# Leaky activation of the second MoE split between ScalarE and VectorE, with both engines' orders changed

## What was changed

ScalarE now computes both sides of the leaky function: `neg = relu(-h)` and `relu(h)`, from PSUM (c11) or from the sums in place; VectorE joins them in one operation, `neg * (-alpha) + relu(h)`, where it had two. `minus_alpha` is computed once. TensorE's p1 of block 1 and p6 of the later blocks wait for ScalarE's two passes over c11 in place of VectorE's. The orders of both engines change.

```diff
+            act.wait_ge(alpha_in, 16)
+            nc.scalar.activation(minus_alpha[:, :], alpha_c[:, :], ACT.Copy, scale=-1.0).then_inc(alpha_ok, 1)
...
+            def sides(b, j, name):
+                n = g_count(b, j, name)
+                if name == "c11":
+                    act.wait_ge(prod_ok, prod_count(b, j, "p2"))
+                    if n > 4:
+                        act.wait_ge(glo_ok, n - 4)
+                    h, dst = psum[:, block_bank(j, "p2"), 0:HALF], g11
+                else:
+                    act.wait_ge(comb_ok, comb_count(b, j, name))
+                    h = dst = {"c12": c12, "c21": c21, "c22": c22}[name]
+                if n > 2:
+                    act.wait_ge(gf_ok, n - 2)
+                nc.scalar.activation(neg[:, n % 2, :], h, ACT.Relu, scale=-1.0)
+                nc.scalar.activation(dst, h, ACT.Relu).then_inc(side_ok, 1)
...
                 for j in range(1, BLOCKS):          # ScalarE
+                    sides(b, j - 1, "c22")
                     keep(b, j, "p1")
+                    sides(b, j - 1, "c21")
                     keep(b, j, "p5")
-                    if j == 1:
-                        round_g(b, 0, "c12")
-                    else:
-                        round_w2_out(b, j)
                     round_g(b, j - 1, "c22")
                     round_g(b, j - 1, "c21")
-                    if j == 1:
-                        round_w2_out(b, j)
+                    sides(b, j, "c11")
+                    round_w2_out(b, j)
+                    round_g(b, j, "c11")
                     if j + 1 < BLOCKS:
                         round_quarters(b, j + 1)
                         round_sums(b, j + 1)
-                    round_g(b, j, "c11")
+                    sides(b, j, "c12")
                     round_g(b, j, "c12")
...
             def leaky(b, j, name):                  # VectorE
-                nc.vector.tensor_scalar(neg[:, n % 2, :], h, 0.0, alpha_c[:, f:f + 1], ALU.min,
-                                        ALU.mult).then_inc(neg_ok, 1)
-                dve.wait_ge(neg_ok, n)
-                nc.vector.scalar_tensor_tensor(dst, h, 0.0, neg[:, n % 2, :], ALU.max, ALU.add).then_inc(gf_ok, 1)
+                dve.wait_ge(side_ok, n)
+                nc.vector.scalar_tensor_tensor(tile, neg[:, n % 2, :], minus_alpha[:, f:f + 1], tile, ALU.mult,
+                                               ALU.add).then_inc(gf_ok, 1)
...
                 for j in range(1, BLOCKS):          # VectorE
-                    if j > 1:
-                        leaky(b, j, "c11")
-                        g_low(b, j - 1, "c22")
-                        g_low(b, j - 1, "c21")
-                        if j + 1 < BLOCKS:
-                            quarters_low(b, j + 1)
-                            sums_low(b, j + 1)
-                        g_low(b, j, "c11")
+                    leaky(b, j - 1, "c22")
+                    leaky(b, j - 1, "c21")
+                    g_low(b, j - 1, "c22")
+                    g_low(b, j - 1, "c21")
+                    leaky(b, j, "c11")
+                    g_low(b, j, "c11")
+                    if j + 1 < BLOCKS:
+                        quarters_low(b, j + 1)
                     upper_sum(b, j)
                     result_12(b, j)
+                    if j + 1 < BLOCKS:
+                        sums_low(b, j + 1)
+                    leaky(b, j, "c12")
+                    lower_sum(b, j)
...
-                        pe.wait_ge(gf_ok, g_made(b, 0, "c11"))      # p1 of block 1
+                        pe.wait_ge(side_ok, g_count(b, 0, "c11"))
...
-                    pe.wait_ge(gf_ok, g_made(b, j, "c11"))          # p6, j > 0
+                    pe.wait_ge(side_ok, g_count(b, j, "c11"))
```

More of the change, by code:

```diff
@@ L89 @@
 G_ORDER = [(j, name) for j in range(BLOCKS) for name in ("c11", "c12", "c22", "c21")]
-G_MADE = G_ORDER[0:2] + [G_ORDER[4]] + G_ORDER[2:4] + G_ORDER[5:]
 def product_order(j):
@@ L170, in moe_attention_kernel @@
         alpha_c = sb("alpha_c", [P, F2])
+        minus_alpha = sb("minus_alpha", [P, F2])
         psum = ctx.enter_context(nc.psum_tensor("psum", [P, 8, 512], fp32))
@@ L342, in moe_attention_kernel @@
         out_ok = sem("out_ok")
-        neg_ok = sem("neg_ok")
+        alpha_ok = sem("alpha_ok")
+        side_ok = sem("side_ok")
         gf_ok = sem("gf_ok")
@@ L387, in g_count @@
             return 4 * BLOCKS * b + G_ORDER.index((j, name)) + 1
-        def g_made(b, j, name):
-            return 4 * BLOCKS * b + G_MADE.index((j, name)) + 1
         def x2_count(b, part, k):
@@ L1162, in keep @@
                                      ACT.Copy).then_inc(keep_ok, 1)
+            def sides(b, j, name):
[12 more added lines that the diff above has]
+                nc.scalar.activation(dst, h, ACT.Relu).then_inc(side_ok, 1)
             def round_g(b, j, name):
-                act.wait_ge(gf_ok, g_made(b, j, name))
+                act.wait_ge(gf_ok, g_count(b, j, name))
                 if j > 1 and name == "c11":
@@ L1235, in _ @@
                 x2_sum(b, 1, "t4")
+                sides(b, 0, "c11")
                 round_quarters(b, 1)
+                round_g(b, 0, "c11")
                 round_sums(b, 1)
-                round_g(b, 0, "c11")
+                sides(b, 0, "c12")
+                round_g(b, 0, "c12")
                 for j in range(1, BLOCKS):
+                    sides(b, j - 1, "c22")
                     keep(b, j, "p1")
+                    sides(b, j - 1, "c21")
                     keep(b, j, "p5")
-                    if j == 1:
-                        round_g(b, 0, "c12")
-                    else:
-                        round_w2_out(b, j)
                     round_g(b, j - 1, "c22")
                     round_g(b, j - 1, "c21")
-                    if j == 1:
-                        round_w2_out(b, j)
+                    sides(b, j, "c11")
+                    round_w2_out(b, j)
+                    round_g(b, j, "c11")
                     if j + 1 < BLOCKS:
@@ L1252, in _ @@
                         round_sums(b, j + 1)
-                    round_g(b, j, "c11")
+                    sides(b, j, "c12")
                     round_g(b, j, "c12")
+                sides(b, BLOCKS - 1, "c22")
+                sides(b, BLOCKS - 1, "c21")
                 round_g(b, BLOCKS - 1, "c22")
@@ L1434, in _ @@
             dve.wait_ge(xlo_ok, X_DONE)
-            dve.wait_ge(alpha_in, 16)
+            dve.wait_ge(alpha_ok, 1)
             def first_gate(b, f):
@@ L1608, in leaky @@
             def leaky(b, j, name):
[L1609 to L1615, removed]
+                n = g_count(b, j, name)
+                dve.wait_ge(side_ok, n)
+                tile = {"c11": g11, "c12": c12, "c21": c21, "c22": c22}[name]
                 f = 2 * j + int(name[1]) - 1
-                nc.vector.tensor_scalar(neg[:, n % 2, :], h, 0.0, alpha_c[:, f:f + 1], ALU.min,
-                                        ALU.mult).then_inc(neg_ok, 1)
-                dve.wait_ge(neg_ok, n)
-                nc.vector.scalar_tensor_tensor(dst, h, 0.0, neg[:, n % 2, :], ALU.max, ALU.add).then_inc(gf_ok, 1)
+                nc.vector.scalar_tensor_tensor(tile, neg[:, n % 2, :], minus_alpha[:, f:f + 1], tile, ALU.mult,
+                                               ALU.add).then_inc(gf_ok, 1)
             def g_low(b, j, name):
@@ L1674, in _ @@
                 x2_lower(b, 1)
+                upper_sum(b, 0)
                 leaky(b, 0, "c11")
-                upper_sum(b, 0)
+                result_12(b, 0)
                 quarters_low(b, 1)
-                result_12(b, 0)
+                g_low(b, 0, "c11")
                 sums_low(b, 1)
                 lower_sum(b, 0)
-                g_low(b, 0, "c11")
+                leaky(b, 0, "c12")
                 result_21(b, 0)
                 result_22(b, 0)
-                leaky(b, 0, "c12")
@@ L1686, in _ @@
-                leaky(b, 1, "c11")
                 g_low(b, 0, "c12")
[L1688 to L1691, removed]
                 for j in range(1, BLOCKS):
-                    if j > 1:
-                        leaky(b, j, "c11")
-                        g_low(b, j - 1, "c22")
-                        g_low(b, j - 1, "c21")
-                        if j + 1 < BLOCKS:
-                            quarters_low(b, j + 1)
-                            sums_low(b, j + 1)
-                        g_low(b, j, "c11")
+                    leaky(b, j - 1, "c22")
@@ L1716, in _ @@
-                    if j > 1:
+                        result_22(b, j)
+                        g_low(b, j, "c12")
+                    else:
+                        result_22(b, j)
+                        g_low(b, j, "c12")
                         result_21(b, j)
-                    leaky(b, j, "c21")
+                leaky(b, BLOCKS - 1, "c22")
+                leaky(b, BLOCKS - 1, "c21")
                 g_low(b, BLOCKS - 1, "c22")
```

## The program it belongs to

```python
def _moe2_ref(x, w_in, w_out, alpha):      # x 1536x512, w_in 512x2048, w_out 2048x512
    h = x @ w_in
    g = np.maximum(h, 0.0) + alpha * np.minimum(h, 0.0)   # alpha: one value per column of h, 0 to 0.3
    return (g @ w_out).astype(np.float32)
```

## Where the time went without the edit

| | |
|---|---|
| median of 3 runs (lowest, highest) | 810.99 us (809.52, 810.99) |
| profiled execution | 809.74 us |
| its span | 807.9 us |
| PE busy, whole span | 785.2 us (97%) |
| DVE, ACT, POOL busy, whole span | 619.8, 455.2, 377.1 us |
| PE busy, 465 to 480 us and 480 to 530 us (second MoE, b = 0) | 15.00 of 15.00, 50.00 of 50.00 us |
| PE busy, 685 to 700 us and 700 to 715 us (second MoE, b = 1) | 14.96 and 13.69 of 15.00 us |
| DVE busy, 685 to 700 us and 700 to 715 us | 14.47 and 14.38 of 15.00 us |
| PE, DVE and ACT busy, 730 to 795 us | 64.62, 48.42 and 20.77 of 65.00 us |
| one ScalarE pass over 128x384 from PSUM (L1161, mean) | 492 ns |
| granted TensorE clock (share of full speed) | 1.00 in all these stretches |

### Profiler output for the unedited kernel

The page is one execution under the profiler, slowest core; times in us unless marked ns, Lnnn a source line. Parts: engine busy times, 40 slices in busy tenths (PEclk is TensorE's granted clock), DMA queues, the critical chain, the costliest instruction groups (busy, mean ns, idle before and its releaser), DMA issues.

```text
span 807.9 us, 12660 instructions
## 1 busy us (share of the span) xinstructions
PE 785.2 (97%) x4460; PEld 732.5 (91%) x4460; DVE 619.8 (77%) x1066; ACT 455.2 (56%) x888; POOL 377.1 (47%) x330
## 2 busy tenths in 40 slices
PE   6999999999998999999999999999999999999998
PEld 6899999999977999999988888899999999888886
DVE  5999999999998888731499778659787028988764
ACT  3888888888887567642353342246676225522331
POOL 3342342342407866763544342186775545434320
PEclk9999999999999999999999999999999999999999
DMA  7954654653501022322403113041212232131102
GB/s 174 214 121 111 142 119 109 141 119 90 121 4 53 1 80 64 88 60 61 121 29 104 53 55 120 11 131 52 80 53 71 74 92 80 53 102 55 53 27 79
DMA packets 98751, 67.89 MB, mean 84 GB/s; under 512 B 31640, under 2 KB 86936, under 8 KB 98688
## 3 DMA queue, kind: packets, MB, share of 16 engines
q1 hardware_dynamic: 97056, 66.67, 31.6%
q10 hardware_dynamic: 1568, 0.39, 0.3%
q0 software_dynamic: 64, 0.00, 0.0%
HBM read 45.10 MB, written 3.15 MB: 60 GB/s over the span
## 4 chain that ended last, share of the span: by engine, by line
PE 77%; DVE 11%; ACT 7%; POOL 2%; issue 2%; DMA 1%; DVEq 0%; POOLq 0%; ACTq 0%
PE psum L1854 18%; PE psum L1855 18%; PE psum L1856 18%; PE psum L1750 9%; PE psum L1832 6%; ACT prob L944 3%; PE psum L1811 3%; PE psum L1808 3%; ACT pt_hi L918 2%; DVE g_lo L1627 1%; DVE t_lo L1520 1%; DVE in_lo L1570 1%; DVE xs L1352 1%; DVE ut_lo L1476 1%; POOL xs L765 1%
## 5 line engine op out<-in xcount | busy, mean ns | idle before, releaser
L1279 DVE TENSOR_TENSOR pt_lo<-psum,pt_hi 128x384 fp32r<-128x384 f32 x192 | 97.3, 547 | 10.7 <-ACT pt_hi L918 9.5
L918 ACT ACTIVATE pt_hi<-psum 128x384 fp32r<-128x384 f32 x192 | 84.0, 489 | 33.5 <-PE psum L1750 30.8
L944 ACT ACTIVATE prob<-psum,rbias 128x768 f32<-128x768 f32 x96 | 96.0, 999 | 6.1 <-DVE rbias L1294 6.1
L1286 DVE TENSOR_REDUCE negmax<-psum 128x1 f32<-128x768 f32 x96 | 91.0, 947 | 0.2 <-PE psum L1811 0.2
L1750 PE MATMUL psum<-ident,prob 128*128 128x128 f32 x576 | 82.7, 280 | 8.4 <-ACT prob L944 8.3
L1750 PEld LDWEIGHTS psum<-ident,prob 128*128 128x128 f32 x576 | 63.7, 141 | 22.8 <-ACT prob L944 18.5
L1854 PE MATMUL psum<-w_hi,g_hi 128*128 128x512 f32 x192 | 76.0, 396 | 0.1
L1855 PE MATMUL psum<-w_lo,g_hi 128*128 128x512 f32 x192 | 76.0, 396 | 0.0
L1856 PE MATMUL psum<-w_hi,g_lo 128*128 128x512 f32 x192 | 75.9, 395 | 0.0
L848 POOL TENSOR_TENSOR w_lo<-w_out_raw,w_hi 128x512 fp32r<-128x512 f32 x32 | 43.1, 1370 | 68.9 <-ACT w_hi L1152 68.9
L837 POOL TENSOR_TENSOR w_lo<-w_raw,w_hi 128x1024 fp32r<-128x1024 f32 x18 | 43.5, 2419 | 62.0 <-ACT w_hi L969 62.0
(11 more groups left out here) (217 smaller groups left out, 2348.9 us busy)
## 6 DMA issues: line engine op xcount, KB each, us to landing
w_out_raw<-moe_w_out SPq DMA_DIRECT2D x32, 256.0 KB, 2.9
w_raw<-moe_w_in SPq DMA_DIRECT2D x32, 256.0 KB, 3.8
w_raw<-moe_w_gate SPq DMA_DIRECT2D x24, 256.0 KB, 3.2
w_raw<-moe_w_val SPq DMA_DIRECT2D x24, 256.0 KB, 3.3
w_raw<-moe_w_out SPq DMA_DIRECT2D x32, 192.0 KB, 2.7
ka<-tk_hi SPq DMA_DIRECT2D x30, 192.0 KB
raw_k<-k SPq DMA_DIRECT2D x16, 192.0 KB, 3.3
raw_v<-v SPq DMA_DIRECT2D x8, 384.0 KB, 3.3
```

What stands on the lines that cost most here:

```text
L918: nc.scalar.activation(pt_hi[:, at // GROUP % 2, 3 * hf:3 * hf + 3, t_cols(t)], u.rearrange("p (k n) -> p k n", k=3), ACT.Copy).then_inc(h ...
L944: nc.scalar.activation(prob[:, g % 2, :].rearrange("p (h n) -> p h n", h=2), psum[:, s0:s0 + 2, 0:HALF], ACT.Exp, bias=rbias[:, u, 0:1], s ...
L1279: nc.vector.tensor_tensor(pt_lo[part], u.rearrange("p (k n) -> p k n", k=3), pt_hi[part].bitcast(fp32), ALU.subtract).then_inc(lo_ok, 1)
L1286: nc.vector.tensor_reduce(negmax[:, u, 0:1], psum[:, s0:s0 + 2, 0:HALF], AX.XY, ALU.max, negate=True).then_inc(max_ok, 1)
```

## Forecast, written ahead of the run

TensorE was taken to bound the second MoE, so only its waits could be won: 2 x 1.3 us less some 0.8 us left over, 1.8 us. 811.0 - 1.8 = 809.2 us, between 806.8 and 812.5 us.

## Timing with the edit

The kernel now needs 0.59% more time.

The kernel became slower: 814.7 us (median of 6 runs, 814.48 to 815.82) against 810.25 us (807.47 to 811.12) for the kernel before, a ratio of 1.0059 with a 95% interval of 1.0046 to 1.0073, or 3.7 to 5.9 us. The profiled execution took 815.39 us.

The account below looks back on a forecast made before the run.

Parts of the forecast that it names:

- TensorE sets the time, and only its waits can be won: Second MoE: TensorE busy without a gap, no matmul removed; the sizeable waits are two of 1.3 us, one per pass.
- One of two leaky operations leaves VectorE: VectorE, second MoE: 0.42 us of 0.98 us goes, 64 times, some 27 us in all, nearly all off the path.
- The 1.31 us wait of block 2: TensorE's p7 waits for u2 behind low quarters and low sums; low sums moved behind bring u2 forward by up to 1.22 us.
- the low quarters ahead of u2 in block 1: Counter-effect in block 1: low quarters wait for ScalarE's new passes and stand ahead of u2; no separate size given.
- I expect most of the two waits to go: Second MoE, one VectorE-sum wait per pass: 2 x 1.3 us less some 0.8 us left over, 1.8 us in all.
- The way to slower: w_lo slows low quarters to 1.80 us; p7 waits 0.4 us in 14 blocks, about 815 us; slower by over 0.2%: 0.22.
- The slack: Ahead of p7 in each block: u2 is due only about half a microsecond after it was ready before.

## Looking back

### Why the prediction was wrong

The forecast was 809.2 us, 0.22% less than the 811.0 us it started from; measured were 814.7 us, 0.59% more than before. The main cause of the slowdown is one place in VectorE's new order: the low quarters of the next block (the low parts of its weight quarters) stand ahead of the sum u2 that TensorE's p7 waits for. With these two changed round alone, the changed kernel fell from 814.7 to 811.1 us. The second cause is the new order around blocks 0 and 1: with it put back too, the late matmul starts of a pass lose 1.5 and not 3.0 us. The third is not in any engine's order: the 64-byte tile minus_alpha shifts every tile allocated behind it, and in the traces the down stage (the last product of the first MoE, whose code is unchanged) takes 50.7 and not 50.0 us, 1.4 us in two passes. The time of the changed kernel does not show the third: with that tile moved behind all others it took 814.5 us (812.5 to 815.2) against 814.7 us.

- **TensorE sets the time, and only its waits can be won: right for the second MoE in the main.** It lost 3.6 us there with the same matmuls, 2.6 us of it by waits and gaps. But "busy without a gap" was read from busy times, and these hide short gaps: by matmul starts the second MoE of the kernel before lost 1.7 and 2.2 us a pass beside the wait of block 2. And the pace of the matmuls themselves changed: the down stage lost 1.4 us without a wait.
- **One of two leaky operations leaves VectorE, some 27 us, nearly all off the path: right.** VectorE's busy time fell by 23 us while the kernel became slower.
- **The 1.31 us wait of block 2 goes: right, and given back elsewhere.** It is gone in both passes. But the same order put the low quarters ahead of u2 in block 1, and p7 now waits there. The prediction named this and gave it no price; by matmul starts it is 0.55 us a pass.
- **"I expect most of the two waits to go", with 0.8 us left over: the step that failed.** It took 0.8 us for all that the new orders could cost. By matmul starts they cost, a pass, 0.55 us at p7 of block 1, 5 x 0.26 us at p7 of blocks 2 to 6, and 0.8, 0.6 and 1.3 us at p1, p5 and p2 of block 1, 4.5 us in all. Even with the wait of block 2 gone, and some short gaps of the kernel before with it, all late starts of a pass lost 4.8 us, where they had lost 3.3 and 3.8: 2.6 us more in two passes, where the prediction had 1.8 us less. The costs of p1, p5 and p2 stand where VectorE's and ScalarE's lists around blocks 0 and 1 were changed: c12 and low c11 ahead of low quarters and low sums, and both sides of c22 ahead of the copy of p1. The diff shows these moves, and the prediction did not walk through them. With them put back as well, with the tiles at their old addresses and u2 ahead of the low quarters, the kernel took 805.9 us.
- **The way to slower, that w_lo moves onto the low quarters and p7 waits in each block, 815 us: this is what happened, and its chance was set too low.** The first instruction of the low quarters took 1.78 us beside w_lo. A wait cost 0.26 us and not 0.4, and it came in 10 blocks and not in 14; the last block of a pass has no next quarters, and block 1 has a wait of its own size. That 815 us agrees with 814.7 is partly luck, as the other two causes were not in it.
- **The slack, the time from u2 being ready to p7 starting in the kernel before, was put at about half a microsecond: right.** It was 0.46 us in one later block (742.87 to 743.33 us). Against it the new order set low quarters slowed by 1.1 us, so p7 had to be expected late in every block, and this way should have had the larger chance.

That the slow low quarters come from GpSimd working at the same time is what the traces show: 1.78 us beside w_lo, 0.69 us with w2_out rounded earlier and 0.68 us with u2 first, while u2 and c12 take 1.15 us together with w_lo running beside the first of them and 1.13 us behind it. The low quarters have both inputs in SBUF, and u2 has one of its two in PSUM. The Trainium skill, "SBUF — State Buffer", section "Who interferes with whom", has this as a rule: an instruction of VectorE with two SBUF inputs contends with a GpSimd instruction that reads SBUF, and one with at most one SBUF input, outside VectorE's 2-port modes, does not. The trace agrees, 1.78 against 0.68 us for the low quarters and no change for u2. But it was not enough to remove this contention: with w_lo moved away from the low quarters by rounding w2_out earlier, the kernel still took 813.8 us, since the delay went over to the low parts of c22 and c21 (1.34 and 1.64 us) and from there through ScalarE to the low quarters.

What stays open: why the shifted addresses slow the matmuls of the down stage. Unused 64 bytes alone do it (50.8 against 50.0 us in each down stage, and 811.7 against 810.0 us for the kernel before, ratio 1.0021 with an interval of 1.0012 to 1.0030), but which of its tiles matters was not tried. Between the changed kernel (814.7 us) and the one with all put back but the split (805.9 us) lie 9 us; the traces give 7.6 us to the second MoE and 1.4 us to the down stage. How the 7.6 us divide was isolated on the chip only for the place of u2 (3.7 us in the traces). The rest lies with the orders around blocks 0 and 1 (2.9 us by the late starts), and with what the second MoE itself gains from the old addresses: 0.3 to 0.4 us a pass in the trace of the changed kernel with minus_alpha last, and nothing in sum where the kernel before got the pad. A split with the order of the kernel before throughout was not tried, and neither was that order change without the split.

### What to carry to other kernels

Where one engine is busy without a gap, relief of another was worth nothing here (23 us less on VectorE, and a slower kernel), and every place in the other engines' orders is a deadline: for each result that the full engine waits for, list what stands ahead of it in the new order on all engines, the first and second block included, and take the durations that instructions have beside the other engines' work (1.78 and not 0.68 us here). Put what the full engine waits for ahead of work for the next block. And put a new small tile behind the others, or try the old kernel with a pad of the same size, before a small difference is explained by the change.

### What the runs showed of the hardware that was not expected

- 64 bytes more in front of the tiles made the down stage, whose code and data are the same, 0.77 us longer out of 50.0 us in both passes (176 against 174 ns from matmul to matmul), and the kernel with nothing but this pad took 811.7 us against 810.0 us.
- A matmul stream can lose 0.26 us at a wait without any idle time in the profile: starts 0.41 and 0.26 us apart where 0.23 and 0.175 us are usual. The second MoE's two passes showed 2.6 us more busy time on TensorE with the same matmuls, and only differences of starts show where it was lost.
